# Six early loads of a fused attention and gated-MLP kernel issued from ScalarE's queue instead of SyncE's

### What is the reference?

```python
# B, H, S, D = 2, 8, 768, 64; 512 model columns
def attention(q, k, v, mem_k, mem_v):          # chunks of 32 queries, 16 keys left, 8 right
    for each chunk c:
        k_full = concat(mem_k, k[c_start - 16 : c_end + 8]); v_full likewise
        a = softmax(q_c @ k_full.T / sqrt(D));  out_c = a @ v_full

def moe(x, w_in, g_ln, w_sg, b_sg, w_out):
    u, v = split(gelu(x @ w_in))
    v_n = (v - mean(v)) / sqrt(var(v) + 1e-6) * g_ln
    return x + (u * (w_sg @ v_n + b_sg)) @ w_out

def moe2(x, w_in, conv_w, w_out):
    h = relu(x @ w_in)
    return (h * sigmoid(conv3(h, conv_w))) @ w_out
```

### What was edited?

ScalarE issues six loads at the head of its program, ahead of its first activation: v of unit 0, chunks 0 to 3, v of unit 1. SyncE leaves these six out and issues the rest in the order of before. Buffers, sizes and semaphores stay.

```diff
+BY_SCALAR = (("v", 0), ("chunk", 0), ("chunk", 1), ("chunk", 2), ("chunk", 3), ("v", 1))
...
             for what, n in load_order():
-                {"qk": load_qk, "v": load_v, "chunk": load_chunk}[what](n)
+                if (what, n) not in BY_SCALAR:
+                    {"qk": load_qk, "v": load_v, "chunk": load_chunk}[what](n)
...
+            for what, n in BY_SCALAR:
+                if what == "v":
+                    act.dma_start(v_sb[:, n, :, :, :, :], v_win[n, :, :, :, :, :]).then_inc(v_in[n], 16)
+                else:
+                    act.dma_start(raws[RAW_SLOT[n]][:, :], weights[n, :, :]).then_inc(raw_in[RAW_SLOT[n]], 16)
             act.wait_ge(half_ok, 1)
             nc.scalar.activation(exp_warm[:, :], half_neg[:, :], ACT.Exp)
```

### What did one profiled run look like?

The page is one execution under the profiler, slowest core; times in us unless marked ns, Lnnn a source line. Parts: engine busy times, 40 slices in busy tenths (PEclk is TensorE's granted clock), DMA queues, the critical chain, the costliest instruction groups (busy, mean ns, idle before and its releaser), DMA issues.

```text
span 327.3 us, 6556 instructions
## 1 busy us (share of the span) xinstructions
PE 322.2 (98%) x2754; PEld 294.4 (90%) x2754; DVE 174.4 (53%) x266; ACT 146.0 (45%) x250; POOL 114.5 (35%) x132
## 2 busy tenths in 40 slices
PE   8999999999999999999999999999999999999996
PEld 4677888888889999999999999999999988888886
DVE  1555455554298489965434335899999970000000
ACT  2666554555677560000022226988888841010101
POOL 3666452223189887743388770000000000000000
PEclk9999999999999999999999999999999999999999
DMA  7986566452040002110013221111110002010101
GB/s 275 409 323 249 191 234 216 156 184 86 3 114 0 2 0 60 39 33 2 0 32 98 64 65 20 34 46 32 32 35 0 0 8 91 32 66 32 64 32 67
DMA packets 11262, 28.04 MB, mean 86 GB/s; under 512 B 1504, under 2 KB 1760, under 8 KB 11232
## 3 DMA queue, kind: packets, MB, share of 16 engines
q1 hardware_dynamic: 11232, 27.61, 24.6%
HBM read 24.46 MB, written 3.15 MB: 84 GB/s over the span
## 4 chain that ended last, share of the span: by engine, by line
PE 96%; POOL 1%; issue 1%; ACT 1%; DVE 0%; POOLq 0%; ACTq 0%
PE psum L412 85%; PE psum L503 4%; PE psum L472 3%; PE psum L488 2%; PE psum L512 2%; PE psum L448 1%; POOL wu_r L356 1%; DVE x_r L654 0%; DVE x_r L652 0%; POOL p_sb L977 0%; ACT wu_r L345 0%; ACT at_sb L775 0%; POOL warm L957 0%; ACT ob L943 0%; ACT x_f L782 0%
## 5 line engine op out<-in xcount | busy, mean ns | idle before, releaser
L412 PE MATMUL psum<-y_r,i_hi 128*128 128x384 f32 x256 | 64.9, 334 | 0.0
L412 PE MATMUL psum<-sg_r,vn_r 128*128 128x384 f32 x288 | 50.1, 334 | 0.0
L412 PEld LDWEIGHTS psum<-sg_r,vn_r 128*128 128x128 f32 x288 | 49.9, 188 | 0.0
L412 PEld LDWEIGHTS psum<-y_r,i_hi 128*128 128x128 f32 x256 | 46.2, 188 | 0.0
L412 PE MATMUL psum<-y_r,i_lo 128*128 128x384 f32 x128 | 42.8, 334 | 0.0
L892 ACT ACTIVATE y_r<-yw 128x384 fp32r<-128x384 f32 x16 | 8.4, 526 | 62.4 <-DVE yw L717 62.4
L412 PE MATMUL psum<-x_r,wu_r 128*128 128x384 f32 x192 | 35.9, 339 | 0.0
L412 PE MATMUL psum<-wv_r,x_r 128*128 128x512 f32 x144 | 35.3, 394 | 0.1
L412 PE MATMUL psum<-gated_r,wo_r 128*128 128x384 f32 x192 | 33.4, 334 | 0.0
L412 PEld LDWEIGHTS psum<-gated_r,wo_r 128*128 128x128 f32 x192 | 33.3, 188 | 0.0
L412 PEld LDWEIGHTS psum<-x_r,wu_r 128*128 128x128 f32 x192 | 33.0, 188 | 0.2
(11 more groups left out here) (86 smaller groups left out, 538.0 us busy)
## 6 DMA issues: line engine op xcount, KB each, us to landing
raw<-weights SPq DMA_DIRECT2D x29, 256.0 KB, 2.6
qk_sb<-qk SPq DMA_DIRECT2D x11, 656.0 KB, 6.3
v_sb<-v_win SPq DMA_DIRECT2D x12, 512.0 KB, 4.4
result<-ob SPq DMA_DIRECT2D x11, 256.0 KB, 2.0
raw_e<-weights SPq DMA_DIRECT2D x8, 256.0 KB, 6.8
qk_sb<-qk SPq DMA_DIRECT2D x2, 328.0 KB, 3.1
b_bc<-b_sg SPq DMA_DIRECT2D x1, 384.0 KB, 4.2
result<-ob SPq DMA_DIRECT2D x2, 128.0 KB, 1.8
```

Source lines behind the costliest of these rows:

```text
L412: last = nc.tensor.matmul(psum[0:m, bank, 0:n], stat(a, t), mov(b, t), start=(t == 0 and i == 0), stop=(t == tiles - 1 and i == 2))
```

### What were the times without the change?

| | before |
|---|---|
| time, median of 3 runs | 329.31 us (329.15 to 329.71) |
| the profiled execution: time, span | 329.49 us, 327.3 us |
| granted TensorE clock | 1.000 |
| busy: PE, DVE, ACT, POOL | 98%, 53%, 45%, 35% |
| chain that ended last, by engine | PE 96%, POOL 1%, issue 1%, ACT 1% |
| DMA moved | 28.04 MB, mean 86 GB/s |

### Faster or slower?

The kernel needs nearly the same time, 0.5% more.

| | before | after |
|---|---|---|
| median of 9 runs | 329.48 us (329.00 to 329.81) | 330.49 us (330.27 to 332.13) |
| profiled execution: time, span | 329.49, 327.3 us | 330.49, 328.3 us |
| ratio | | 1.005, 95% interval 1.0031 to 1.0068 |

Slower by 0.3% in the median and by 0.5% in the ratio, whose interval lies above 1. The nine times of the changed kernel form two groups: five at 330.27 to 330.49 us, four at 331.80 to 332.13. The median is one of the first group; the ratio also carries the second.

The account below looks back on a forecast made before the run. The prediction took TensorE, 96% of the chain of waits, to bound the kernel, so a late start is paid in full. From 329.3 us, +1.0, +0.3 and -0.1 gave +1.2: 330.5 us, range 329.2 to 331.8.

Parts of the forecast that it names:

- Main cause: At the start, v and wv compete from the first instant with unit 0's q and k; slower, chance 0.60.
- Equal shares between the queues: In the first loads, with equal shares unit 0's second half lands after 1,312 KB instead of 656, some 6.4 us.
- The 0.8 us that the prediction set between data and semaphore: At unit 0's second half: about 0.8 us from data to semaphore, part of the landing at some 6.4 us.
- Its 0.6 us for the bytes past 5 us: At unit 0's second half: 1,312 KB against about 1,090 KB in by 5 us, so about 0.6 us more.
- The term of 1.0 us: At unit 0's scores: second half lands at some 6.4 us, wanted near 5.4, so +1.0 us.
- Unit 1's load, 0.3 us: At the second scores: unit 1's q and k, later too, add perhaps 0.3 us.
- Weights that arrive earlier, 0.1 us back: On ScalarE: weights arriving earlier are read behind the exponential anyway and give back about 0.1 us.
- ScalarE's issues cost nothing: Before ScalarE's first exponential at 7.72 us: six issues fit into 5.51 us of idle time, costing the chain nothing.
- The other side, that SyncE's requests keep their place: At the start: SyncE's requests keep their place, warm-up covers the rest, earlier wv helps: 328.8 us; faster 0.15, same 0.25.

### Why was the prediction right, and what it left out?

**Main cause: right.** The kernel became slower because v and the first weights (wv), sent out by ScalarE from the first instant, take bandwidth from the first load that TensorE waits for, the q and k of unit 0 (the first 128 queries), 656 KB in two halves. The second half of that load lands at 6.59 us instead of about 4.5. TensorE wanted it near 5.4 us, so about half of these 2.0 us cost nothing; the first scores end 1.1 us later, the second begin 1.00 us later, and the span grows by 1.0 us. With the six loads kept on ScalarE but issued after unit 0's first half had landed (chunks 0 and 1 first), the kernel took 329.49 us against 329.55 before, ratio 1.0002 (0.9993 to 1.0012). With v of unit 0 alone on ScalarE, the faster half of the runs lost about 0.5 us. So neither the second queue nor ScalarE's issuing costs time by itself; the competition does.

**Equal shares between the queues: right.** The prediction let both queues share alike, so that the second half lands when 1,312 KB have come in instead of 656, at about 6.4 us; measured 6.59. The queues did share alike: by 5.8 us SyncE's had moved 0.66 MB, about the size of unit 0's q and k, and ScalarE's 0.69. The 0.8 us that the prediction set between data and semaphore is the time from there to 6.59, though the trace does not tell whether bytes of later loads are among the 0.66 MB. Its 0.6 us for the bytes past 5 us should be 0.7, since its 1,312 KB are of 1,024 bytes and its 1,090 KB of 1,000. The term of 1.0 us was right.

**Unit 1's load, 0.3 us: too much.** The prediction took this load to need 6.8 us before; that is the median of two loads, and unit 1's own needed 6.3. With the change it lands about 8.8 us after the start, 0.9 later than before, but TensorE, itself late, asks for it only at 9.59 us. This delay lies behind the first one and costs nothing.

**Weights that arrive earlier, 0.1 us back: nothing.** ScalarE rounds them behind its first exponential, which the scores release, and that came 1.2 us later.

**ScalarE's issues cost nothing: right.** They and the load of the activation table end at 5.4 us, and ScalarE still idled 3.31 us before its first exponential.

**The other side, that SyncE's requests keep their place: fell.** The first half of unit 0's q and k landed 4.4 us after issue instead of 2.9.

**The exact hit is luck in part.** The terms added up to 1.2 us, and 1.0 is what the faster runs show; the prediction also started from 329.3 us, the median of three runs, where nine gave 329.48, and the two errors cancel. The median of the changed kernel lies in its faster group by five runs to four, and three of the nine runs (331.92 to 332.13 us) lie above the range of 329.2 to 331.8.

**What was left out: TensorE's clock.** Of the first 16 runs of the changed kernel 6 took 331.8 to 332.3 us, about 1.5 us more than the others, and these make the ratio 1.005 where 330.4 us alone would be 1.003. The prediction counted the wait as time and nothing else. But what TensorE does while it waits also decides when its faster speed is there. With 6 instead of 10 of the warm-up products that TensorE does ahead of the first scores, the loads landed at the same instants, yet TensorE stayed at its slower speed until about 12 us: the 14 filler products behind the first scores took 4.95 us instead of 2.64, and all four runs 332.25 us or more. With 16 warm-up products, which leave no gap, five runs stayed at 330.46 to 331.12 us. And with v put ahead of unit 0's q and k on SyncE, TensorE had been at its faster speed, then had nothing to do for 1.88 us, and its granted clock fell to 0.50.

That the long runs of the changed kernel are this effect is inferred and not shown, for none of them was profiled. Later loads would be the other explanation: among the profiled executions they came up to 0.4 us later, and that execution took 330.87 us. If it is the clock, the records speak for a late rise and not for a fall: the mean granted clock of all six is 1.000, as in the four runs with 6 warm-up products, while the profiled run whose clock fell has 0.995.

The Trainium skill, in "TensorE: Matmul & The Clock Gate", section "What's actually happening", lets TensorE's clock follow how busy it was. The trace agrees: the granted clock read 0.50 after an idle stretch of 1.88 us when v was put ahead of unit 0's q and k on SyncE.

### What carries over to other kernels?

At the start, order the loads by the instant at which each is first needed, and where a second engine issues loads, hold these back until the first awaited one has landed: issued at once, they take bandwidth from it. Here holding them back brought the time of one queue again, 329.49 against 329.55 us, and no gain over it. What counts is how far the awaited load lands behind the instant at which it is wanted: 512 KB beside it made it land 1.4 us later, and the faster half of the runs lost 0.5 us, since TensorE had other work for the rest. When TensorE waits at the start, look at the durations of the products after the wait as well as at the wait.

### What did the runs show of the hardware?

The same 128x416 bf16 product shows a duration of 554 ns at the slower speed and 339 ns at the faster; 14 back to back took 4.95 or 2.64 us. The granted-clock column read 1.00 while products took 551 to 554 ns at the start of every profiled run, with 6 warm-up products until about 12 us. In these first microseconds it read 0.50 only in the run with v ahead of unit 0's q and k on SyncE, after products had been fast once (339 ns): early in a run the durations tell the speed, the column doesn't. With 16 warm-up products they ran without a break from 1.22 to 6.9 us, all at the slower speed, while with 10 the scores ran fast from 6.63 us although TensorE had idled about 1 us: the instant of the rise is not given by the work done alone.
